# A causal token mix and a relu-squared MLP in split fp32: another opening, first relu on two engines, second x summed by TensorE

## Chip, cores and metric

The kernel runs on one core of one Trainium2 chip. The metric is the device time of one launch, in microseconds (us). Engines in the rows: PE is TensorE (PEld its weight loads), DVE VectorE, ACT ScalarE, POOL GpSimd, SP the engine that issues most DMAs.

## The reference

```python
w = softmax(weight_gen)                    # over the K = 7 taps, per token and head
attn[b, s, h, :] = sum_k w[b, s, h, k] * x[b, s - 6 + k, h, :]    # zeros ahead of each batch's start
h = attn @ w_in                            # 192 -> 2048
g = s * relu(h) ** 2 + b
out = g @ w_out                            # 2048 -> 192
```

There are 4 x 4096 tokens of 192 channels in 8 heads of 24; all arrays are float32.

## The kernel before

Each of the 128 partitions holds 128 consecutive tokens. The kernel takes 32 steps, each of 4 tokens of every partition: 512 columns, the moving side of all large products. Every fp32 operand is split into a high part (rounded by a copy) and a low part (value minus high), and a product is the sum of high x high, high x low and low x high.

**Token mix.** DVE makes softmax weights (`shift_weights`, exp on ACT, `normalise_weights`), seven products of x rows with weights (`taps`, L649) and six sums (`add_tap`, L664; the last, L667 and L668, writes `attn_a` and `attn_b`). Its result is x of the MLP. Step 0 is special: DVE writes seven products to `first_taps` (L624), and TensorE adds and transposes them in one (`sum_first_attn`, 16 transposes for each product, into PSUM banks `op`). The x of steps 1 and 2 is transposed by TensorE from `attn_a` and `attn_b` (12 transposes, L894 and L900), inside `second_product` of the step before; later ones by DVE and DMA. `lo_of_attn` and `hi_of_attn` split the transposed x.

**MLP.** A step has four groups g of four 128-row tiles of h. `first_product(i, g)` writes them to the four PSUM banks `hp`: 36 matmuls of 64 rows in 18 passes, the two 64-row halves of the array side by side. Banks come in two pairs q; ACT takes relu of a pair (L457, 1024 columns), squares it (L461), and ACT or DVE rounds it to `g_hi` (L468 even pairs, L476 odd pairs on ACT; L729, L732 on DVE); DVE subtracts for `g_lo` (`split_g`, L736). `second_product(i, g)` adds g x w_out to the banks `op` (L1028 high, L1035 low), four rounds n of four tiles j. TensorE's order is first_product(i, g), then second_product(i, g-1), the last one of a step after the next step's first first_product; step 0's last is done in two halves of two tiles (`half`), the first of them ahead of first_product(1, 0), with `column_sums` (ones x `wo_sums`, L1001) between.

**What orders the work.** The order on each engine is written out by hand (`first_step`, `second_step`, `step`); engines wait on semaphores. `relu_done`, `g_lo_ready`, `h_bank_left` (a bank pair has been written by its half of the array, the other may go on), `wo_lo_ready` and `g_used` are those that hold TensorE back in the opening. Input DMAs of step 0 are issued by SP and ACT at the start; POOL issues accumulating DMAs, one queue in order: four `sum_wo`, one `add_wo_to_lo(2)` that makes the low part of group 2 of w_out by adding w_out to its negated high part, and two `fold_sums` for `column_sums`.

Of the kernel before, what the change touches and what calls it, by code (L numbers as in the profile page):

```python
# [38 lines left out]
def mix_and_mlp(nc, x, weight_gen, moe_w_in, moe_w_out, moe_s, moe_b, out):  # L39
# [14 lines left out]
    DVE_TOK = STEP - 1  # L54
# [12 lines left out]
    with ExitStack() as ctx:  # L67
# [71 lines left out]
        pool_step = sem("pool_step")  # L139
# [8 lines left out]
        wo_lo_added = sem("wo_lo_added")  # L148
        wo_lo3_ready = sem("wo_lo3_ready")
# [13 lines left out]
        tap_ready = sem("tap_ready")  # L163
        sum_ready = sem("sum_ready")
# [15 lines left out]
        relu_done = sem("relu_done")  # L180
        square_done = sem("square_done")
# [32 lines left out]
        def first_block_b():  # L214
            return op[D2:P, 2:4, 0:STEP * D2].rearrange("p h (t c) -> p t h c", t=STEP)
# [15 lines left out]
        def store_last(queue, n, t):  # L231
            queue.dma_start(last_quarter_rows[:, n * PAIR:(n + 1) * PAIR, t * D:(t + 1) * D],
                            out_sb[t * Q:(t + 1) * Q, n * PAIR:(n + 1) * PAIR, :]).then_inc(last_stored, FETCH)

# [127 lines left out]
        def _(pool):  # L362


            for q in range(PAIR):
                zero_batch_start(nc.gpsimd, 0, q).then_inc(pool_zeroed, 1)
                pool.wait_ge(pool_zeroed, q + 1)
            nc.gpsimd.memset(ones[:, :], 1.0).then_inc(pool_step, 1)
            pool.wait_ge(pool_step, 1)
# [16 lines left out]
            def add_wo_to_lo(g):  # L386
                tiles = slice(g * GROUP, (g + 1) * GROUP)
                pool.wait_ge(wo_neg_ready, 1)
                pool.dma_start(wo[:, tiles, 1, :], w_out_tiles[:, tiles, :], accum_op=ALU.add).then_inc(wo_lo_added, FETCH)
# [10 lines left out]
            sum_wo(3)  # L400
            fold_sums(NG, 2)
# [24 lines left out]
        def _(act):  # L426
# [18 lines left out]
            def first_hi_of_attn_b():  # L445
                act.wait_ge(t_ready, 2)
                nc.scalar.activation(by_tile(xT2[D2:P, 0, :]), first_block_b(), ACT.Copy).then_inc(t_hi_ready, 1)
                act.wait_ge(t_hi_ready, 2)
# [41 lines left out]
            def first_step():  # L490
                exp_weights(1)
                relu(0, 0, True)
                square(0, 0)
                relu(0, 1, True)
                square(0, 1)
                hi_of_odd_g(1)
# [17 lines left out]
                hi_of_wo(3)  # L514
                act.wait_ge(sb_loaded, 2 * FETCH)
# [6 lines left out]
                hi_of_attn_b(1)  # L522

            def step(i, second=False, third=False, weights=True, last=False):
                if second:
                    exp_weights(2)
                else:
                    square(i - 1, PAIRS - 1)
                for q in range(PAIRS - 2):
# [40 lines left out]

            hi_of_w1(0)
            hi_of_wo(0)
            hi_of_wo(1)
            hi_of_attn_a(0, first=True)
            first_hi_of_attn_b()
            hi_of_w1(1)
# [16 lines left out]
        def _(dve):  # L593
# [21 lines left out]
            def first_step_taps():  # L615
# [3 lines left out]
                for k in reversed(range(K)):  # L619
                    if k == K - 2:  # L620
                        dve.wait_ge(x_halo_loaded[0], 2 * B * FETCH)
                        dve.wait_ge(pool_zeroed, PAIR)
                        dve.wait_ge(dve_zeroed, B - PAIR)
                    nc.vector.tensor_tensor(  # L624
                        first_taps[:, k, :, :].rearrange("p t (h g) -> p t h g", h=H),
                        x_in[:, 0, k:k + STEP, :].rearrange("p t (h g) -> p t h g", h=H),
                        w_soft[:, :, :, k].unsqueeze(3).to_broadcast([P, STEP, H, G]),
                        ALU.mult).then_inc(tap_ready, 1)

            def sums_before(i):  # L630
                return (K - 1) * (i - 1)

            def taps(i, parity, ks, x_count, halo=False, by_pe=False, after_pe=False):
# [22 lines left out]
                if K - 1 in ks:  # L656
# [14 lines left out]
            def parts_of_x(n, first=False):  # L671
                dve.wait_ge(sum_ready, (K - 1) * n)
# [29 lines left out]
            def lo_of_attn(i, first=False):  # L702
# [4 lines left out]
                if first:  # L707
# [395 lines left out]
```

## Time and profile before

| | us |
|---|---|
| median of 3 runs (1140.88 to 1141.27) | 1141.14 |
| the profiled execution | 1140.76 |
| its span, first to last instruction | 1139.0 |
| TensorE busy in the span | 1125.6 |
| VectorE busy | 916.5 |
| ScalarE busy | 721.9 |

The profiled execution is 1.76 us longer than its span. The matmuls' busy share counts overlapping instructions once; the weight loads lie beside them.

### The profile page before, as it was taken

What the parts mean: (1) busy time and instruction counts of PE and PEld (TensorE: products, weight loads), DVE (VectorE), ACT (ScalarE), POOL (GpSimd) and SP (SyncE); (2) the same over time, 40 slices, a digit from 0 to 9 for tenths busy, and PEclk for the clock granted to TensorE, in tenths of its full rate; (3) what the DMA queues carried; (4) which work ended last, traced back from release to release, by engine and by line L of the source; (5) the groups of instructions that cost most, each with busy time, mean ns of one, the idle gap of its engine ahead of it and who ended that gap; (6) DMA issues with size and microseconds to landing.
All of it is one profiled execution on the core that took longest, in us unless ns stands there. A gap on an engine that the chain in (4) does not pass through costs nothing.

```text
span 1139.0 us, 31522 instructions
## 1 busy us (share of the span) xinstructions
PE 1125.6 (99%) x12940; PEld 1117.1 (98%) x12940; DVE 916.5 (80%) x1101; ACT 721.9 (63%) x733; POOL 123.4 (11%) x79
## 2 busy tenths in 40 slices
PE   6999999999999999999999999999999999999998
PEld 5999999999999999999999999999999999999998
DVE  8889787778877788877888777888778887778834
ACT  6777665566566666665665666666656666666663
POOL 2100111110111101111001111011110011110111
PEclk9999999999999999999999999999999999999999
DMA  9412324333234243343332442433433334424121
GB/s 254 92 54 64 83 91 118 90 91 105 75 106 117 71 110 80 89 117 87 94 97 77 111 117 67 115 78 91 117 82 99 84 87 115 117 64 116 36 58 29
DMA packets 97416, 106.73 MB, mean 94 GB/s; under 512 B 7186, under 2 KB 77729, under 8 KB 97389
## 3 DMA queue, kind: packets, MB, share of 16 engines
q1 hardware_dynamic: 94437, 103.61, 34.9%
q0 software_dynamic: 2512, 2.26, 1.3%
q10 hardware_dynamic: 440, 0.47, 0.2%
q8 instruction: 20, 0.33, 0.1%
q14 instruction: 7, 0.06, 0.0%
HBM read 70.63 MB, written 35.39 MB: 93 GB/s over the span
## 4 chain that ended last, share of the span: by engine, by line
PE 95%; DVE 0%; issue 0%; DVEq 0%
PE hp L991 45%; PE op L1028 35%; PE op L1035 16%; DVE scratch L774 0%; DVE g_lo L736 0%; DVE scratch L770 0%; DVE attn_b L668 0%; DVE wo L699 0%; PE hp L1001 0%; PE hp L894 0%; PE hp L900 0%; DVE scratch L667 0%; DVEq L767 0%
## 5 line engine op out<-in xcount | busy, mean ns | idle before, releaser
L1028 PE MATMUL op<-wo,g_hi 64*128 64x384 f32 x4096 | 600.9, 356 | 0.4 <-DVE g_lo L736 0.3
L1035 PE MATMUL op<-wo,g_lo 64*128 64x192 f32 x4096 | 585.1, 247 | 0.0
L457 ACT ACTIVATE scratch<-hp 128x1024 f32<-128x1024 f32 x255 | 256.6, 1019 | 375.7 <-PE hp L991 374.3
L1035 PEld LDWEIGHTS op<-wo,g_lo 64*128 64x128 f32 x4096 | 493.9, 188 | 0.3
L1028 PEld LDWEIGHTS op<-wo,g_hi 64*128 64x128 f32 x4096 | 486.7, 184 | 1.4 <-issue 0.4
L736 DVE TENSOR_TENSOR g_lo<-scratch,g_hi 128x1024 fp32r<-128x1024 f32 x255 | 324.3, 1272 | 188.8 <-ACT g_hi L468 182.6
L991 PE MATMUL hp<-xT1s,w_hi 64*128 64x512 f32 x2048 | 345.8, 390 | 0.6 <-ACT xT1s L435 0.4
L461 ACT ACTIVATE scratch<-scratch 128x1024 f32<-128x1024 f32 x255 | 270.1, 1059 | 6.1
L991 PE MATMUL hp<-xT1s,w_lo 64*128 64x512 f32 x1024 | 227.7, 391 | 0.0
L991 PEld LDWEIGHTS hp<-xT1s,w_hi 64*128 64x128 f32 x2048 | 223.7, 184 | 4.0 <-PE hp L991 0.9
L649 DVE TENSOR_TENSOR tap<-x_in,w_soft 128x768 f32<-128x768 f32 x186 | 177.5, 955 | 3.2
L664 DVE TENSOR_TENSOR acc<-acc,tap 128x768 f32<-128x768 f32 x184 | 175.2, 952 | 1.2
L991 PE MATMUL hp<-xT2s,w_hi 64*128 64x512 f32 x1024 | 172.5, 389 | 0.0
L411 POOL TENSOR_TENSOR scratch<-scratch 128x768 f32<-128x768 f32 x30 | 55.5, 1850 | 965.6 <-DVE tap L649 905.9
L468 ACT ACTIVATE g_hi<-scratch 128x1024 fp32r<-128x1024 f32 x127 | 134.8, 1061 | 10.4
L991 PEld LDWEIGHTS hp<-xT1s,w_lo 64*128 64x128 f32 x1024 | 121.9, 185 | 1.2
L991 PEld LDWEIGHTS hp<-xT2s,w_hi 64*128 64x128 f32 x1024 | 119.9, 184 | 1.5 <-DVE xT2s L711 0.2
L991 PE MATMUL hp<-xT2s,w_lo 64*128 64x512 f32 x512 | 113.8, 391 | 0.0
L729 DVE CAST g_hi<-scratch 128x1024 fp32r<-128x1024 f32 x119 | 81.6, 685 | 2.7 <-PE op L1035 2.7
L991 PEld LDWEIGHTS hp<-xT2s,w_lo 64*128 64x128 f32 x512 | 60.8, 184 | 0.6
L415 POOL TENSOR_TENSOR scratch<-scratch,bias 128x768 f32<-128x768 f32 x30 | 55.6, 1853 | 4.3
L488 ACT ACTIVATE scratch<-op,s_col 128x1536 f32<-128x1536 f32 x30 | 46.0, 1532 | 0.1
(68 smaller groups left out, 270.7 us busy)
## 6 DMA issues: line engine op xcount, KB each, us to landing
x_in<-in_x SPq DMA_DIRECT2D x30, 960.0 KB, 4.9
x_bounce<-x_parts SPq DMA_DIRECT2D x116, 192.0 KB, 3.6
xT1s<-x_bounce SPq DMA_DIRECT2D x29, 512.0 KB, 3.8
xT2s<-x_bounce SPq DMA_DIRECT2D x58, 256.0 KB, 4.9
out<-scratch SPq DMA_DIRECT2D x124, 96.0 KB, 1.8
w_in<-in_weight_gen SPq DMA_DIRECT2D x32, 112.0 KB, 2.0
wo_raw<-in_moe_w_out SPq DMA_DIRECT2D x4, 384.0 KB, 6.8
wo_sums<-in_moe_w_out POOLq DMA_DIRECT2D x4, 384.0 KB, 7.8
```

The lines of the kernel that those rows point to most:

```text
L411: nc.gpsimd.tensor_tensor(out_sums[:, :, 0:D], out_sums[:, :, 0:D], out_sums[:, :, D:2 * D], ALU.add).then_inc(out_added, 1)
L415: nc.gpsimd.tensor_tensor(out_sb[:, :, :], out_sums[:, :, 0:D], bias[:, :].unsqueeze(1).to_broadcast([P, STEP, D]), ALU.add).then_inc(out_ ...
L457: nc.scalar.activation(r[:, b, :], hp[:, PAIR * b:PAIR * (b + 1), :], ACT.Relu).then_inc(relu_done, 1)
L461: nc.scalar.activation(r[:, q % 2, :], r[:, q % 2, :], ACT.Square).then_inc(square_done, 1)
L468: nc.scalar.activation(g_hi[:, q // 2 % 2, 0:PAIR, :], r[:, 0, :].rearrange("p (f n) -> p f n", f=PAIR), ACT.Copy).then_inc(g_hi_even_read ...
L649: nc.vector.tensor_tensor(product.rearrange("p t (h g) -> p t h g", h=H), x_in[:, parity, k:k + STEP, :].rearrange("p t (h g) -> p t h g", ...
L664: nc.vector.tensor_tensor(acc[:, :, :], acc[:, :, :], tap[:, k % 2, :, :], ALU.add).then_inc(sum_ready, 1)
L729: nc.vector.tensor_copy(g_hi[:, buf, tiles, :], pair).then_inc(g_hi_odd_ready, 1)
L736: nc.vector.tensor_tensor(g_lo[:, buf, tiles, :], pair, g_hi[:, buf, tiles, :].bitcast(F32), ALU.subtract).then_inc(g_lo_ready, 1)
L991: mm = nc.tensor.matmul(hp[:, j, :], w, xt, start=start, stop=stop)
L1028: nc.tensor.matmul(op[:, t, 0:2 * D], g_hi[rows[h], g % 2, j, t * P:(t + 1) * P], wo[rows[h], k, :, :].rearrange("p a d -> p (a d)"), star ...
L1035: mm = nc.tensor.matmul(op[:, t, 0:D], g_lo[rows[h], g % 2, j, t * P:(t + 1) * P], wo[rows[h], k, 0, :], start=False, stop=(k == FT - 1 an ...
```

## The change

Step 0: POOL writes `ones` first; TensorE multiplies ones by ones 14 times (two 64-row matmuls each) into `hp[:, 2:4]` before anything else. DVE splits product K-2 into tokens 1 to 3 (ahead of the wait for the halo rows) and token 0, and makes only two tokens of product 0; the other two tokens are 16 ScalarE activations of 24 columns, scaled by a column of `w_soft`. On ACT, `hi_of_wo(0)` goes behind `hi_of_w1(1)` and `hi_of_wo(1)` into the step. The wait for w1's low part moves from pass 0 to pass 1 of first_product(0, 0), whose passes are reordered. The first relu is split between ACT (bank 0) and DVE (bank 1); DVE rounds pairs 1 and 3 itself. Group 3 of w_out's low part goes the way of group 2 (ACT negates, POOL adds by DMA) in place of a DVE subtraction. second_product(0, 0) runs in two halves.

Step 1's x: DVE leaves out the last sum, and TensorE adds the last product by transposing both parts into the same banks (32 transposes). Step 1's first pair is rounded by DVE (`round_g`), its second by ACT, ahead of taps of step 2.

```diff
@@ POOL @@
+            nc.gpsimd.memset(ones[:, :], 1.0).then_inc(ones_ready, 1)
...
             def add_wo_to_lo(g):
                 tiles = slice(g * GROUP, (g + 1) * GROUP)
-                pool.wait_ge(wo_neg_ready, 1)
+                pool.wait_ge(wo_neg_ready, g - 1)
...
             sum_wo(3)
+            add_wo_to_lo(3)
             fold_sums(NG, 2)
             fold_sums(NG + 1, 1)
...
@@ ACT @@
             def first_step():
                 exp_weights(1)
-                relu(0, 0, True)
+                act.wait_ge(h_ready, 1)
+                nc.scalar.activation(r[:, 0, 0:N], hp[:, 0, :], ACT.Relu).then_inc(relu_done, 1)
+                relu(0, 1, True)
+                act.wait_ge(second_bank_relu_done, 1)
                 square(0, 0)
-                relu(0, 1, True)
                 square(0, 1)
-                hi_of_odd_g(1)
                 hi_of_w1(2)
                 relu(0, 2, True)
                 square(0, 2)
                 hi_of_g(0, 2, True)
                 relu(0, 3, True)
+                hi_of_wo(1)
                 hi_of_w1(3)
                 square(0, 3)
-                hi_of_odd_g(3)
...
                 hi_of_wo(3)
+                neg_of_wo(3)
...
@@ ACT @@
+            def first_products():
+                act.wait_ge(w_soft_ready, 1)
+                act.wait_ge(x_halo_loaded[0], 2 * B * FETCH)
...
+                for t in range(STEP - ACT_TOK, STEP):
+                    for h in range(H):
+                        last = nc.scalar.activation(first_taps[:, 0, t, h * G:(h + 1) * G], x_in[:, 0, t, h * G:(h + 1) * G], ACT.Copy,
+                                                    scale=w_soft[:, t, h, 0:1])
+                last.then_inc(act_tap_ready, 1)
...
@@ DVE @@
+                products(K - 1, 0, STEP).then_inc(tap_ready, 1)
+                products(K - 2, 1, STEP - 1)
+                dve.wait_ge(x_halo_loaded[0], 2 * B * FETCH)
...
+                products(K - 2, 0, 1).then_inc(tap_ready, 1)
+                for k in reversed(range(1, K - 2)):
+                    products(k, 0, STEP).then_inc(tap_ready, 1)
+                products(0, 0, STEP - ACT_TOK).then_inc(tap_ready, 1)
...
@@ DVE @@
             def first_step():
                 lo_of_attn(0, first=True)
                 shift_weights(1)
                 lo_of_w1(1)
+                relu_of_second_bank()
+                lo_of_wo(0, wo_lo_ready)
                 normalise_weights(1)
-                lo_of_wo(0, wo_lo_ready)
                 split_g(0, 0, True, own_rounding=True)
-                split_g(0, 1, True, rounded=True)
+                split_g(0, 1, True)
                 lo_of_w1(2)
-                lo_of_wo(1, wo_lo_ready)
                 taps(1, 1, range(0, 2), FETCH, halo=True, by_pe=True)
                 split_g(0, 2, True)
+                lo_of_wo(1, wo_lo_ready)
+                split_g(0, 3, True)
                 lo_of_w1(3)
-                split_g(0, 3, True, rounded=True)
...
-                lo_of_wo(3, wo_lo3_ready)
                 split_g(0, 6)
...
@@ second_step @@
-                taps(2, 0, range(0, 1), 2 * FETCH, by_pe=True)
+                round_g(1, 0)
                 first_output()
                 split_g(1, 0)
                 split_g(1, 1, rounded=True)
-                taps(2, 0, range(1, 4), 2 * FETCH, by_pe=True)
+                taps(2, 0, range(0, 4), 2 * FETCH, by_pe=True)
...
@@ PE @@
+            def sum_second_attn():
+                for n, part in enumerate((acc[:, :, :], tap[:, (K - 1) % 2, :, :])):
+                    for t in range(STEP):
+                        for h in range(2):
+                            last_a = nc.tensor.matmul(hp[:, h, t * D2:(t + 1) * D2], part[rows[h], t, 0:P], ident[rows[h], rows[h]],
+                                                      start=n == 0 and t == 0, stop=n == 1 and t == STEP - 1, is_transpose=True)
...
-                    order = [(A, False, (0, 2)), (B, False, (0, 2)), (A, False, (1,)), (B, False, (1,)), (A, True, (0, 2, 1)),
-                             (A_, False, every), (B, True, (0, 2, 1)), (B_, False, every)]
+                    order = [(A, False, (0, 2)), (B, False, (0, 2)), (A, False, (1,)), (A, True, (0, 2)), (B, False, (1,)),
+                             (A, True, (1,)), (B, True, (0, 2, 1)), (A_, False, every), (B_, False, every)]
...
-                    turns, a_done = (8, 14), 11
+                    turns, a_done = (8, 11), 14
...
-                        if n == 9:
+                        if n == 12:
                             pe.wait_ge(h_bank_left, 1)
...
+                            if first and g == 1:
+                                pe.wait_ge(second_bank_relu_done, 1)
...
+                        for half in (0, 1) if first and g == 1 else (None,):
+                            second_product(i, g - 1, first, transposes_next=(g == NG - 1 and transposes_next), half=half)
...
+            def warm_up():
+                pe.wait_ge(ones_ready, 1)
+                for n in range(WARM_UP):
+                    for h in range(2):
+                        nc.tensor.matmul(hp[:, 2 + h, 0:P], ones[rows[h], :], ones[rows[h], :], start=True, stop=True)
```

## Rows read from the trace of the kernel before

**Rows 1.** The page: busy time, share of the span and instructions of each engine.

```profile
PE 1125.6 (99%) x12940; PEld 1117.1 (98%) x12940; DVE 916.5 (80%) x1101; ACT 721.9 (63%) x733; POOL 123.4 (11%) x79
```

**Rows 2.** Stretches: from:to, length, busy us (count) by engine, PEclk, DMA.

```profile
60.00:1133.00 1073.00, 1072.94 (x12326) 1070.46 (x12324) 861.94 (x1022) 679.93 (x681) 111.09 (x60) 1.00 0.35 90
6.00:8.00 2.00, 0.67 (x13) 0.70 (x14) 1.15 (x2) 0.00 (x0) 0.00 (x0) 1.00 1.00 191
```

**Rows 3.** The chain in order of time: start, us, what (later stretch).

```profile
65.31 4.16 PE hp L991 x36
...
74.03 4.16 PE hp L991 x36
```

**Rows 4.** Timeline of VectorE, opening: start, us, instruction, idle before and its releaser.

```profile
8.00 5.30 DVE L624 TENSOR_TENSOR scratch<-x_in,w_soft 128x768 f32<-128x768 f32 x6 [0.82 <-DMA x_in<-in_x]
```

**Rows 5.** Timeline of TensorE and ScalarE, opening.

```profile
7.33 0.69 PE L910 MATMUL op<-ident,scratch 64*128 64x64 f32 x8 [7.33 <-DVE scratch L624]
...
12.53 0.42 PE L910 MATMUL op<-ident,scratch 64*128 64x64 f32 x8
...
13.86 0.60 ACT L435 ACTIVATE xT1s<-op 128x512 fp32r<-128x512 f32 x1 [1.41 <-PE op L910]
14.51 0.50 PE L991 MATMUL hp<-xT1s,w_hi 64*128 64x512 f32 x2 [0.43 <-ACT xT1s L435]
```

**Rows 6.** Groups of ScalarE by shape: count, busy us, mean ns.

```profile
L457 ACT ACTIVATE scratch<-hp 128x1024 f32<-128x1024 f32 x255 | 256.6, 1019 | 375.7 <-PE hp L991 374.3 <-DVE g_lo L736 1.4
L488 ACT ACTIVATE scratch<-op,s_col 128x1536 f32<-128x1536 f32 x30 | 46.0, 1532 | 0.1
```

**Rows 7.** Timeline, ScalarE: two activations one behind the other, and the next.

```profile
28.47 0.41 ACT L558 ACTIVATE w_hi<-w_raw 128x256 fp32r<-128x256 f32 x1
28.77 1.05 ACT L461 ACTIVATE scratch<-scratch 128x1024 f32<-128x1024 f32 x1
```

**Rows 8.** Timeline of TensorE and its weight loads, first_product(0, 0) and (0, 1).

```profile
18.70 0.30 PEld L991 LDWEIGHTS hp<-xT1s,w_hi 64*128 64x128 f32 x4 [0.49 <-PE hp L991]
...
19.51 0.62 PE L991 MATMUL hp<-xT1s,w_hi 64*128 64x512 f32 x4
...
21.08 0.30 PEld L991 LDWEIGHTS hp<-xT1s,w_hi 64*128 64x128 f32 x4 [0.46 <-ACT scratch L457]
```

**Rows 9.** Timeline of TensorE: second products and transposes at the end of step 0.

```profile
23.96 0.34 PE L1028 MATMUL op<-wo,g_hi 64*128 64x384 f32 x2
...
46.13 0.41 PE L894 MATMUL hp<-ident,scratch 64*128 64x64 f32 x8
...
46.96 0.44 PE L1028 MATMUL op<-wo,g_hi 64*128 64x384 f32 x2 [0.30 <-DVE g_lo L736]
```

**Rows 10.** Timeline of VectorE in step 0.

```profile
31.02 1.23 DVE L736 TENSOR_TENSOR g_lo<-scratch,g_hi 128x1024 fp32r<-128x1024 f32 x1 [0.86 <-ACT g_hi L476]
...
43.78 0.69 DVE L667 TENSOR_TENSOR scratch<-acc,tap 128x512 f32<-128x512 f32 x1
...
45.60 1.22 DVE L736 TENSOR_TENSOR g_lo<-scratch,g_hi 128x1024 fp32r<-128x1024 f32 x1
```

**Rows 11.** Timeline of POOL: its last DMAs of step 0.

```profile
34.01 1.39 POOL L380 DMA_DIRECT2D wo_sums<-in_moe_w_out  x1
41.69 0.88 POOL L384 DMA_DIRECT2D wo_sums<-wo_sums  x1 [6.29 <-DMA wo_sums<-in_moe_w_out]
44.99 0.85 POOL L384 DMA_DIRECT2D wo_sums<-wo_sums  x1 [2.42 <-DMA wo_sums<-wo_sums]
```

**Rows 12.** DMA issues, first 60 us: KB each, median us from issue to landing.

```profile
wo<-in_moe_w_out POOLq DMA_DIRECT2D x1, 384.0 KB, 5.2
```

**Rows 13.** Timeline, step 1: starts of second products, VectorE's splits.

```profile
61.06 0.44 PE L1028 MATMUL op<-wo,g_hi 64*128 64x384 f32 x2
...
74.96 2.35 DVE L736 TENSOR_TENSOR g_lo<-scratch,g_hi 128x1024 fp32r<-128x1024 f32 x2
...
78.03 0.34 PE L1028 MATMUL op<-wo,g_hi 64*128 64x384 f32 x2
```

More of the change, by code:

```diff
@@ L526, in step @@
                     exp_weights(2)
+                    relu(i, 0)
+                    square(i, 0)
+                    relu(i, 1)
+                    square(i, 1)
+                    hi_of_odd_g(1, i)
                 else:
                     square(i - 1, PAIRS - 1)
-                for q in range(PAIRS - 2):
+                for q in range(PAIR if second else 0, PAIRS - 2):
                     relu(i, q)
@@ L655, in taps @@
                         add_tap(i, k - 1, by_pe)
-                if K - 1 in ks:
+                if K - 1 in ks and not halo:
                     add_tap(i, K - 1, by_pe)
@@ L895, in transpose_attn_a @@
                 last.then_inc(t_ready, 1)
+            def sum_second_attn():
[4 more added lines that the diff above has]
+                                                      start=n == 0 and t == 0, stop=n == 1 and t == STEP - 1, is_transpose=True)
+                last_a.then_inc(t_ready, 1)
+                for n, part in enumerate((acc[:, :, :], tap[:, (K - 1) % 2, :, :])):
+                    for t in range(STEP):
+                        for h in range(2):
+                            last_b = nc.tensor.matmul(hp[:, 2 + h, t * D2:(t + 1) * D2], part[rows[h], t, D - P:D], ident[rows[h], rows[h]],
+                                                      start=n == 0 and t == 0, stop=n == 1 and t == STEP - 1, is_transpose=True)
+                last_b.then_inc(t_ready, 1)
             def transpose_attn_b():
@@ L1006, in second_product @@
                 n_before = i * NG + g
[L1007 removed]
+                halves_before = 0 if g == 0 else 1
+                bank_left, left = (first_half_bank_left, 2 * halves_before) if half == 0 else (op_bank_left, 2 * n_before)
                 if first and g < 2:
@@ L1039, in second_product @@
                         mm.then_inc(bank_left, 1)
-                    if transposes_here:
+                    if transposes_here and first:
+                        sum_second_attn()
+                    elif transposes_here:
                         transpose_attn_a()
@@ L1064, in step @@
                             pe.wait_ge(out_sums_ready, i - 1)
-                        second_product(i, g - 1, first, transposes_next=(g == NG - 1 and transposes_next))
+                        for half in (0, 1) if first and g == 1 else (None,):
+                            second_product(i, g - 1, first, transposes_next=(g == NG - 1 and transposes_next), half=half)
                     elif not first:
                         second_product(i - 1, NG - 1, half=1 if second else None)
+            def warm_up():
+                pe.wait_ge(ones_ready, 1)
+                for n in range(WARM_UP):
+                    for h in range(2):
+                        nc.tensor.matmul(hp[:, 2 + h, 0:P], ones[rows[h], :], ones[rows[h], :], start=True, stop=True)
+            warm_up()
             pe.wait_ge(ident_ready, 1)
```

95 lines of the change are left out of this document (55 added, 40 removed).

## The prediction

> **What bounds the kernel now.** I read the page's busy times first: TensorE is busy 1125.6 of 1139.0 us, VectorE 916.5 [rows 1]. Then busy time by stretch: from 60 to 1133 us TensorE is busy 1072.94 of 1073.00 us [rows 2], so nothing that another engine does there can shorten the time. In the chain, a first_product (18 passes, 36 matmuls) takes 4.16 us, 0.23 a pass, and the next group's begins 8.72 us later [rows 3], so a second_product takes 4.56. The change touches none of this; its gain is what TensorE stops waiting before 60 us, less any work added to it. So the timelines of the first 80 us decide, read engine against engine. TensorE starts on products of taps at 7.33, when VectorE has the first, and on first_product at 14.51 [rows 5]. From there on, four first_products and three second_products at full pace and the transposes would take 4 x 4.16 + 3 x 4.56 = 30.3 us and 0.5; it stands at 46.96 instead of 45.3 [rows 9].
>
> **Part 1, the opening.** VectorE waits 0.82 us for the halo rows and makes its last six products from 8.00 to 13.30 [rows 4], 0.88 apiece. Now three tokens of the second product lie in that wait (0.68 us by the element, from 7.1), the fourth costs 0.28 from 8.00, four whole products 3.52, and half of the last 0.48: end 12.36. That is 0.94 earlier, if nothing else is later. ScalarE, which waited then, has the other half: 16 activations of 24 columns from 8.00 on. No row has such a small one. Below: two plain activations with one behind the other are 0.30 us apart at 256 columns [rows 7], and 232 columns less would leave 0.10. The scale from a column adds something: 1532 ns for 1536 columns against 1019 for 1024 from PSUM [rows 6] is 0.09 more than 512 columns at 0.83 ns. So 0.19 each is what I take; above stands the whole 0.41 of 256 columns [rows 7]. At 0.19 they end at 11.1, w1's high part (0.94 for both pieces, the second 0.41 by rows 7) at 12.1, in time for VectorE's low part at 12.3 and for the high part of x at 12.92, which before ran at 13.86 [rows 5]. It is late from 0.25 apiece on. What it costs then is a rival below.
>
> The Trainium skill ("ScalarE: Activation LUTs", What ACT_TABLE_LOAD costs) gives an ACTIVATE 186 ns plus 0.833 per element, 93 more for a column operand, and an overlap of 93 back to back: as an estimate by it 0.21 apiece, end 11.3. Against small pieces stands "VectorE: DVE Perf Modes", The TRN2 errata, which has every small instruction pay its fixed latency: without overlap 0.30 apiece, end 12.8, and x's high part would be 0.8 late. The 0.30 spacing at 256 columns, which run 0.41 by themselves, speaks for overlap here.
>
> The products of ones lie in TensorE's wait until 7.33. The nearest rows for one are passes of 512 columns at 0.23; with twice the passes for full fp32 and half the clock, 14 pairs take from 2 to 6 us from 1.1 on, so they end before 7.3 and cost nothing; the upper end leaves 0.2. What they buy: the granted clock reads 1.00 (2.4 GHz) throughout, 6 to 8 us too [rows 2], but eight transposes took 0.69 us at 7.33 and 0.42 at 12.53 [rows 5], with nothing but transposes before. I trust the durations. At the slow pace sixteen take 16 x 0.055 = 0.88 us (0.055 is 64 columns at 1.2 GHz), just what VectorE needs for a product (0.88), so TensorE kept up with it. Worth: 0 to 0.2, taken 0, since the last product already came at the fast pace. Sum of part 1: first_product starts 13.57, -0.94.
>
> **Part 2, the first groups.** first_product(0, 0) took from 14.51 to 19.51, 5.00 us: two waits, of which the row of 18.70 is one, stand right behind the pass whose end they ask for [rows 8]. Now three passes lie between (passes 8 and 12, 11 and 15), so both waits go: 4.14 and 0.11 for the first pass. A new wait is late instead: first_product(0, 1) needs both halves of the first relu. The bank is done after pass 14, at 17.29; 512 columns on VectorE take 0.69 [rows 10], so 18.06, where TensorE comes at 17.82. Length 4.49, -0.51. Behind that relu on VectorE stand w_out's low part and the softmax of step 1, which nobody needs yet.
>
> first_product(0, 1) took 4.45 with a wait of 0.3 for the second relu [rows 8, 9]; that relu now runs 18.0 to 19.0, ahead of pass 6: -0.20, end 22.3. Squares follow at 20.0 and 21.0, VectorE's own rounding (under 0.9) and subtraction (1.22, rows 10), behind the softmax that it is in until 20.1, give g_lo at 22.3 and 24.3. second_product(0, 0) took 4.73 (23.96 to 28.69). Its first half finds g_lo there; its second half asks for the first's end and is issued right behind it, which cost about 0.25 at the like waits in rows 8: 0 to 0.3, taken 0.25, so 4.85, +0.12. TensorE is then 1.53 ahead. From there VectorE gains more than it is given: roundings of pairs 1 and 3 (0.7 each) and the half relu go on, two waits for ScalarE's rounding (0.86 the row at 31.02, and its like at 23.32), the last sum and w_out's low part (1.82 from 43.78 to 45.60, rows 10) go. Following both engines, g_lo of pairs 2 and 3 comes at 28.3 and 31.05 (needed 31.3), of 4 and 5 at 39.8 (needed 40.6), the last tap at 42.6, g_lo of pair 6 at 44.8.
>
> **Part 3, the second x.** 32 transposes in place of 12. Eight start 0.26 us apart, 0.033 each [rows 5]: 20 more are 0.65. Below, if halves of the array overlapped, 0.3; above, at the slow pace of 0.055, 1.1. Before, transposes and the wait behind them took 0.83 (46.13 to 46.96, rows 9), 0.30 of it for g_lo. Now 1.04 + 0.06, g_lo no longer late: +0.27. The sum that VectorE leaves out hides nowhere else: it is why g_lo is in time.
>
> **Part 4, step 1.** second_product(1, 0) waited 0.11 for g_lo (61.06, rows 13) and first_product(1, 1) 0.15 for the second relu. Both partners come earlier with the new order (g_lo by 1.7): -0.26. VectorE takes on one rounding, 0.69, and reaches the split of pairs 4 and 5 0.75 earlier than at 74.96, TensorE its second_product 1.5 earlier than 78.03 [rows 13]; the margin of 1.4 for the later pair shrinks to 0.7. It holds.
>
> **Part 5, POOL.** ScalarE negates group 3 of w_out at 38.7; POOL's adding DMA is issued at once and, at 5.2 us to landing [rows 12], is there at 44.0, needed at 45.7. Behind it in POOL's queue stand the two folds, which before were issued at 41.69 and 44.99 [rows 11] and landed 2.5 to 3.0 later; column_sums needs the last at 48.0. I cost it at 0; the cover is 0.5 to 1 us thin.
>
> **Sum:** -0.94 - 0.51 - 0.20 + 0.12 + 0.27 - 0.26 = -1.52. Against its own execution, 1140.76 (span 1139.0 and 1.76 around it), this gives 1139.24; the median of the runs is 0.38 above that execution, so 1141.14 - 1.5 = 1139.6.
>
> **Rivals.** *More.* No wait between halves (0.25), no late relu (0.24), transposes overlapping (0.35) and halo rows landing with VectorE's three tokens done (0.2) would add 1.0: 1138.6. For it: nothing in the trace excludes any; against it: each needs luck. *Given back.* VectorE is 0.2 to 0.5 later in each of the places where I leave it under 0.3 of cover, and its 0.7 in step 1 is gone; the lead shrinks to about 0.6: 1140.5. The trace has every margin above zero, but two of them under 0.3. *POOL's queue, the other side.* The 7.7 us that the sum before it took from 34.01 to 41.69 [rows 11], not 5.2, for the adding DMA: it lands at 46.4, the folds behind it at 49.4 and 52.1, and TensorE waits 0.7 and then 3.7 for column_sums: 1139.6 + 4.4 = 1144.0, slower. It decides from where the last fold lands after 48.0, and the time is over that of before from 49.5 on. For it: one queue in order, and the folds' data are tiny yet take 3 us each. Against: the 7.7 fell while two large DMAs ran together. *ScalarE's small activations* at 0.41 end at 14.6, w1's high part at 15.5, x at 15.5: the start slips 2.6 from 12.92, 1141.14 + 1.1 = 1142.2. *The clock.* If transposes kept the lower level, 5 us of first passes would run at half pace, 2.5 lost: 1142.1. The Trainium skill ("TensorE: Matmul & The Clock Gate", Part 4) says that transposes don't count for the clock; the fall from 0.69 to 0.42 among transposes alone disagrees [rows 5]. *That it doesn't do what it says:* the products of ones may change nothing at all; that is inside the forecast.
>
> **Numbers.** Forecast 0.50, more 0.16, given back 0.15, POOL 0.08, small activations 0.07, clock 0.04. What this kernel's measurement can tell is 0.2%, 2.3 us. Faster by that needs under 1138.9: all of "more", 0.16. Slower needs over 1143.4: most of POOL, 0.06. Same: 0.78. The range, 1138.2 to 1141.6, leaves out POOL, clock and small activations, and little else.
>
> **What would show it.** The first xT1s activation at 12.9; first_product at 13.6 and 4.5 long; 16 activations ending near 11.1; transposes of step 0's end within 1.1 us; TensorE's first half for group 3 at 45.5 to 45.7; column_sums without a wait; g_lo never the releaser of TensorE behind 50 us. It is wrong if TensorE waits for a DMA of POOL, if first_product starts after 14, or if VectorE releases TensorE in step 1.

## The result and the profile after

| | before | after |
|---|---|---|
| median of 5 runs, us | 1141.14 (1140.88 to 1141.32) | 1230.05 (1227.51 to 1230.86) |
| profiled execution, us | 1140.76 | 1230.05 |
| its span, us | 1139.0 | 1228.0 |
| mean granted TensorE clock | 1.00 | 0.96 |
| instruction packets (page, part 3, q8) | 20 | 137 |

The ratio is 1.0776, with an interval of 1.0761 to 1.0790: 7.8% slower. The prediction was wrong in sign and in size.

The page of after, first its busy times [rows 1], then the slices, where TensorE's busy share and clock were 9 in every slice from the second to the last but one, then the DMA queue that brings instructions (packets, MB, share) and the shares of the chain:

```profile
PE 1167.7 (95%) x13016; PEld 1148.3 (94%) x13016; DVE 919.7 (75%) x1102; ACT 722.7 (59%) x746; POOL 125.1 (10%) x80
...
PE   8999998999989899898998989989899898999998
PEclk9999998989989899898998989999899898998999
...
q8 instruction: 137, 2.24, 0.7%
...
PE 93%; issue 4%; DMA 1%; DVE 1%; ACT 0%; SPq 0%; POOL 0%; DVEq 0%
```

VectorE and ScalarE do the same work in the same time. TensorE now stands still for 60 us of its span, 13 before, and the loss is spread over the whole run. TensorE's waits (engine, line, releaser: us in total, times, longest) name what is new:

```profile
PE hp L1051 <- issue: 50.5, 26, 2.6
PE op L967 <- DVE scratch L645: 2.9, 6, 1.7
PE hp L1140 <- POOL ones L371: 1.1, 1, 1.1
PE hp L1061 <- DMA wo_sums<-wo_sums: 0.8, 1, 0.8
```

26 waits ahead of first_product that no engine and no DMA of data releases. The loop has 14 iterations (steps 3 to 30, two steps an iteration), so it jumps back 13 times. The first gap is at 188 us, ahead of step 5, the top of the second iteration; none stands at the top of the first, which is entered from above. So there are two gaps for each jump back. TensorE's timeline behind the first jump, 4 of its rows (start, us, tile, count, idle before it):

```profile
190.57 0.74 PE L1051 MATMUL hp<-xT1s,w_hi 64*128 64x512 f32 x4 [2.46 <-issue]
...
193.45 0.80 PE L1051 MATMUL hp<-xT2s,w_hi 64*128 64x512 f32 x2 [1.68 <-issue]
193.84 0.84 PE L1051 MATMUL hp<-xT2s,w_lo 64*128 64x512 f32 x2
194.26 1.26 PE L1051 MATMUL hp<-xT1s,w_hi 64*128 64x512 f32 x4
```

The same pair of gaps ends at 266.89 and 270.02 us (2.0 and 1.05), and at 343.23 and 346.38 (2.44 and 1.96). An iteration takes 76.3 us there, where eight groups took 8 x 8.72 = 69.8 [rows 3]. Busy time by stretch (bounds, length, PE, PEld, DVE, ACT, POOL, clock, DMA share, GB/s) shows the second half of the loss:

```profile
184.00:186.00 2.00, 2.00 (x33) 2.00 (x32) 0.00 (x0) 1.89 (x3) 1.86 (x2) 1.00 0.00 0
188.00:190.00 2.00, 0.11 (x3) 0.00 (x0) 1.97 (x3) 0.00 (x0) 0.00 (x0) 1.00 0.35 72
190.00:192.00 2.00, 1.20 (x8) 0.90 (x9) 2.00 (x3) 0.00 (x0) 0.00 (x0) 0.94 0.80 177
192.00:194.00 2.00, 0.55 (x3) 0.55 (x4) 1.97 (x3) 0.00 (x0) 0.00 (x0) 0.50 0.61 124
196.00:198.00 2.00, 2.00 (x12) 2.00 (x11) 0.00 (x0) 0.00 (x0) 0.00 (x0) 0.50 0.00 0
198.00:200.00 2.00, 2.00 (x23) 2.00 (x22) 0.00 (x0) 1.34 (x2) 0.00 (x0) 0.86 0.03 8
202.00:204.00 2.00, 2.00 (x31) 2.00 (x29) 1.22 (x2) 1.97 (x3) 0.00 (x0) 1.00 0.00 0
```

The granted clock still reads 1.00 throughout the first gap (188 to 190), falls within 190 to 192, as the second begins, and then reads 0.50 (1.2 GHz): from 196 to 198 TensorE is busy 2.00 of 2.00 us, but a pass takes 0.43 us until about 198.5 (rows above: 193.84, 194.26), against 0.23 [rows 3]. So the gaps come first and the lower clock behind them. Of the 89.0 us by which the span grew, 50.5 are standing still; most of the other 38.5 is work done at the lower level. A mean clock of 0.964 is 88 us at 0.50, 6.8 for each jump back, the second gap among them.

The opening of after, ScalarE, TensorE and VectorE, answers to [rows 4, 5, 8, 9]:

```profile
8.50 3.39 ACT L592 ACTIVATE scratch<-x_in,w_soft 128x24 f32<-128x24 f32 x16 [3.55 <-DMA x_in<-in_x]
...
13.34 0.60 ACT L442 ACTIVATE xT1s<-op 128x512 fp32r<-128x512 f32 x1 [0.62 <-PE op L967]
```

```profile
1.09 4.77 PE L1140 MATMUL hp<-ones 64*128 64x128 f32 x56 [1.09 <-POOL ones L371]
7.54 0.46 PE L967 MATMUL op<-ident,scratch 64*128 64x64 f32 x8 [1.68 <-DVE scratch L645]
...
13.99 0.50 PE L1051 MATMUL hp<-xT1s,w_hi 64*128 64x512 f32 x2 [0.44 <-ACT xT1s L442]
...
45.57 0.43 PE L942 MATMUL hp<-ident,acc 64*128 64x64 f32 x8
...
46.52 0.45 PE L1089 MATMUL op<-wo,g_hi 64*128 64x384 f32 x2
```

```profile
8.45 4.30 DVE L645 TENSOR_TENSOR scratch<-x_in,w_soft 128x192 f32<-128x192 f32 x6 [0.39 <-DMA x_in<-in_x]
```

Up to 46.5 us the change did what it was made to do. The 89 us come from somewhere that no row of the opening shows.

### The profile page after: what moved, and what is told of

It reads as the page before. It is cut to its first block, busy times and chain, and to the rows that moved or that the text cites. A ratio compares the mean times of both kernels' runs of the same rounds, so it can differ in the third digit from the quotient of the medians.

```text
span 1228.0 us, 31677 instructions
## 1 busy us (share of the span) xinstructions
PE 1167.7 (95%) x13016; PEld 1148.3 (94%) x13016; DVE 919.7 (75%) x1102; ACT 722.7 (59%) x746; POOL 125.1 (10%) x80
## 3 DMA queue, kind: packets, MB, share of 16 engines
q8 instruction: 137, 2.24, 0.7%
## 4 chain that ended last, share of the span: by engine, by line
PE 93%; issue 4%; DMA 1%; DVE 1%; ACT 0%; SPq 0%; POOL 0%; DVEq 0%
PE hp L1051 47%; PE op L1089 44%; PE op L1098 2%; DMA wo_sums<-wo_sums 1%; DMA x_in<-in_x 0%; DVE scratch L645 0%; SPq L230 0%; DVE scratch L815 0%; DVE scratch L811 0%; ACT g_hi L483 0%; ACT wo L582 0%; POOL wo L395 0%; ACT wo L577 0%; PE op L967 0%; DVE scratch L785 0%
## 5 line engine op out<-in xcount | busy, mean ns | idle before, releaser
L1089 PEld LDWEIGHTS op<-wo,g_hi 64*128 64x128 f32 x4096 | 565.7, 184 | 1.4 <-issue 0.7
L1098 PEld LDWEIGHTS op<-wo,g_lo 64*128 64x128 f32 x4096 | 564.9, 188 | 0.3
L1051 PE MATMUL hp<-xT1s,w_hi 64*128 64x512 f32 x2048 | 382.3, 406 | 30.7 <-issue 30.1
L1051 PEld LDWEIGHTS hp<-xT1s,w_hi 64*128 64x128 f32 x2048 | 261.4, 194 | 37.1 <-issue 33.7
L1051 PE MATMUL hp<-xT1s,w_lo 64*128 64x512 f32 x1024 | 260.0, 403 | 0.0
L1051 PE MATMUL hp<-xT2s,w_hi 64*128 64x512 f32 x1024 | 199.3, 411 | 20.4 <-issue 20.4
L1051 PEld LDWEIGHTS hp<-xT2s,w_hi 64*128 64x128 f32 x1024 | 141.4, 196 | 27.4 <-issue 23.7
L1051 PEld LDWEIGHTS hp<-xT1s,w_lo 64*128 64x128 f32 x1024 | 152.4, 193 | 2.3
L1051 PE MATMUL hp<-xT2s,w_lo 64*128 64x512 f32 x512 | 134.5, 413 | 0.0
L1051 PEld LDWEIGHTS hp<-xT2s,w_lo 64*128 64x128 f32 x512 | 79.2, 198 | 0.8
```

The lines of the kernel that those rows point to most:

```text
L1051: mm = nc.tensor.matmul(hp[:, j, :], w, xt, start=start, stop=stop)
L1089: nc.tensor.matmul(op[:, t, 0:2 * D], g_hi[rows[h], g % 2, j, t * P:(t + 1) * P], wo[rows[h], k, :, :].rearrange("p a d -> p (a d)"), star ...
L1098: mm = nc.tensor.matmul(op[:, t, 0:D], g_lo[rows[h], g % 2, j, t * P:(t + 1) * P], wo[rows[h], k, 0, :], start=False, stop=(k == FT - 1 an ...
```

## The experiments

**Theory.** The loop of TensorE's program is one piece of instruction memory, and its code is the same in both kernels. The opening ahead of it is longer: counted in the built programs, 2748 instructions of TensorE stand before the loop, 2595 before the change. The 153 more are 112 for the ones, 40 for the 20 transposes more and one wait. q8's packets are 16 KB each (2.24 MB / 137). I take an instruction as 64 bytes, so that a packet is a block of 256; e9 below bears this out, where some 1600 instructions more took 7 packets more. The loop's body is 1649 instructions, 6 blocks and 113: it touches 7 blocks or 8, depending on where in a block it starts. By my count it starts 35 into a block before, and 188 after; the theory is that with 8 blocks touched, the jump back finds its block gone. 137 - 20 = 117 more packets are 9 for each of the 13 jumps back; why 9 and not 8, no run shows. (My expectations below speak of 13 iterations; it is 14 iterations and 13 jumps back.) **Rivals.** What the change adds is itself the cause (the ones, the 32 transposes, the new order of VectorE); or the lower clock comes first and the gaps after it (against this speak the stretches above, and e6 below).

In the table, the start is my count; the true one lies higher by the same number in all (below). "Idle" is an instruction that waits for a semaphore long since reached, two such waits in each.

| run | kernel | start | packets | median us | ratio (interval) |
|---|---|---|---|---|---|
| e2 | before, 153 idle | 188 | 137 | 1241.32 | 1.0874 (1.0857 to 1.0890) |
| e3 | after, no ones | 76 | 20 | 1140.06 | 0.9990 (0.9981 to 0.9999) |
| e1 | after, 80 idle | 12 | 21 | 1145.19 | 1.0037 (1.0024 to 1.0051) |
| e4 | after, 40 idle | 228 | 21 | 1141.57 | 1.0004 (0.9994 to 1.0014) |
| e5 | after, 24 short pairs of ones | 12 | 21 | 1142.68 | 1.0013 (1.0004 to 1.0023) |
| e7 | after, 16 idle | 204 | 138 | 1243.12 | 1.0895 (1.0875 to 1.0916) |
| e6 | after, no ones, 52 idle | 128 | 137 | 1183.94 | 1.0377 (1.0357 to 1.0396) |
| e12 | after, body of 1521 | 188 | 20 | 1108.52 | 0.9715 (0.9686 to 0.9743) |
| e9 | after, steps 3 and 4 ahead of the loop | 6 | 27 | 1140.57 | 0.9996 (0.9987 to 1.0005) |
| e11 | before, the same | 109 | 44 | 1153.10 | 1.0106 (1.0084 to 1.0128) |
| e8 | after, no ones, x of step 1 as before | 36 | 20 | 1141.00 | 1.0000 (0.9991 to 1.0010) |
| e10 | e9, group 3 of w_out as before | 6 | 27 | 1139.92 | 0.9991 (0.9982 to 1.0001) |

**e1 and e2: idle instructions alone.** In e1, behind the ones of after; in e2, ahead of the first transposes of before (306 waits).

```diff
+            for _ in range(160):
+                pe.wait_ge(ident_ready, 1)
```

> The changed kernel with 80 idle instructions more on TensorE in the opening (160 waits on a semaphore that is long set, two to an instruction). Its steady loop is 1649 instructions long, and instructions come in blocks of 16 KB, 256 of 64 bytes. Theory A (place of the loop): before, the loop began at instruction 2595, 35 into a block, and touched 7 blocks; changed it begins at 2748, 188 into a block, touches 8, and they are fetched again in each iteration. With 80 more it begins at 2828, 12 into a block, 7 blocks: the 26 gaps and the lower clock behind them go, and the time is 1139 to 1141 us. Theory B (the products of ones spoil the clock or the array's state for good): stays at 1230. Theory C (one more adding DMA on POOL's queue slows the transfers): stays at 1230.

> The kernel before with 153 idle instructions on TensorE in the opening, and nothing of the change: its loop begins where the changed kernel's does, 188 into a block. Theory A: 1225 to 1235 us, about 137 instruction packets where there were 20, two gaps of about 2 us in each of 13 iterations. Theories B and C: 1141 us, at most 4 more if the idle instructions delay the opening.

With nothing of the change but 153 instructions that do nothing, before becomes as slow as after; with 80 more of them, after is within 0.4% of before. That is 4 us over the range that was expected, and lies in the opening: the idle instructions delay first_product to 19.50 us. e2's instruction queue and waits, before's line L991 being after's L1051:

```profile
q8 instruction: 137, 2.24, 0.7%
```

```profile
PE hp L991 <- issue: 50.8, 26, 2.5
PE op L910 <- issue: 20.3, 1, 20.3
```

The 26 waits and their 50.8 us are like after's 26 and 50.5. The wait of 20.3 is the idle instructions themselves, which delay first_product from 14.51 to 26.20: e2's 100 us over before are about 89 and that delay. The rivals that blame what the change adds fall with e2, which has neither ones nor transposes nor the new order.

**e3: the ones left out.**

```diff
-            warm_up()
```

> The changed kernel without the products of ones (112 instructions and a wait less). Its loop begins 76 into a block, 7 blocks. Theory A: 1139 to 1141 us; beside the run with 80 more instructions it shows what the products of ones are worth by themselves: my step says 0 to 0.2 us. Theory B: 1139 to 1141 too. Theory C: 1230.

The whole change but the ones is worth 0.1%, hardly clear of noise, and no "issue" stands among TensorE's waits. That the ones cost 90 us is true of this program and says nothing of ones: they are 112 of 153 instructions. e3 also tells what they are worth in the opening. Three rows of TensorE's timeline, two eights of transposes and the first pass:

```profile
7.34 0.69 PE L967 MATMUL op<-ident,scratch 64*128 64x64 f32 x8 [7.34 <-DVE scratch L645]
...
13.25 0.64 PE L967 MATMUL op<-ident,scratch 64*128 64x64 f32 x8
...
14.58 0.50 PE L1051 MATMUL hp<-xT1s,w_hi 64*128 64x512 f32 x2 [0.34 <-ACT xT1s L442]
```

Without ones the transposes keep the slow pace to the last, and first_product starts at 14.58, with them at 13.99; the halo rows landed alike (VectorE goes on at 8.46 and 8.45).

**e4, e5: the other edge of the block.** e4 is e1's edit with 80 waits; e5 narrows the ones to 64 columns and makes 24 pairs of them, which adds as many instructions as e1 did, but as matmuls.

```diff
-    WARM_UP = 14
+    WARM_UP = 24
...
-                        nc.tensor.matmul(hp[:, 2 + h, 0:P], ones[rows[h], :], ones[rows[h], :], start=True, stop=True)
+                        nc.tensor.matmul(hp[:, 2 + h, 0:D2], ones[rows[h], :], ones[rows[h], 0:D2], start=True, stop=True)
```

> The changed kernel with 40 idle instructions more on TensorE: the loop begins 228 into a block and touches 8 blocks. Theory A: 1225 to 1235 us, so that idle instructions do not cure anything by themselves. A rival to A, that any added instructions in the opening cure it (by delay): 1139 to 1141.

> The changed kernel with 24 products of ones of 64 columns in place of 14 of 128: 80 TensorE instructions more, and less array time, so nothing waits for them. The loop begins 12 into a block by my count, where idle instructions in the same number cured the loop but delayed the opening to 13.9 us. Place of the loop: no gaps, first_product at 13.6 to 14.1 as in the changed kernel, 1139.0 to 1140.2 us. Against the kernel without ones this shows what the ones are worth: by my step 0 to 0.2 us; by the first runs, where first_product started at 14.58 without and 13.99 with them, 0.6. The rival, that the ones are behind the slowness: over 1200.

e4 contradicts its expectation: 228 should have been slow, and was fast. Either the theory of blocks was false, or my count left out at least 28 instructions that stand ahead of the kernel's own, so that the loop of e4 had crossed into the next block. e6 and e7 were made to tell. e5 had no gaps, as expected, but took 1142.68 us where at most 1140.2 was expected, as its opening was late: the ones ran until the first transposes at 11.38 us, and first_product started at 16.75. Halving the columns did not halve them.

**e6, e7: two more starts.**

```diff
@@ e7 @@
+            for _ in range(32):
+                pe.wait_ge(ident_ready, 1)
@@ e6 @@
-            warm_up()
+            for _ in range(104):
+                pe.wait_ge(ident_ready, 1)
```

> The changed kernel without ones and with 52 idle instructions: the loop begins 128 into a block by my count of the program. Starts at 12, 35, 76 and 228 were fast, at 188 slow twice, which fits a window of slow starts 112 wide (256 less the 1649 - 1536 by which the loop exceeds six blocks, and one) that begins between 77 and 116, if the program stands 28 to 68 instructions further on than I count. Then 128 is slow: about 1225 to 1232 us, 137 instruction packets. If only starts near 188 were slow for another reason, it is at 1140 to 1142.

> The changed kernel with 16 idle instructions, 1.7 us that lie in TensorE's wait: the loop begins 204 into a block by my count. The slow window ends between 188 and 228, so this run halves it: slow (1225 to 1232) or fast (1139.5 to 1141), nothing between, with the instruction packets at 137 or 20 accordingly. A rival in which the cost grows with the distance from a border would give a time between.

The waits of e6, and then of e7:

```profile
PE hp L1051 <- issue: 30.8, 13, 2.7
```

```profile
PE hp L1051 <- issue: 64.5, 26, 2.9
```

Both have the packets that were expected (137 and 138), but neither time lies in its range: e6 is at 1183.94 and e7 at 1243.12, where 1225 to 1232 was expected. The cost depends on the start, not only on the number of blocks. In e6, without ones, there is one gap for each jump back; in e7 two, the second longer than after's. The chain of e7 at the top of an iteration (start, us, what):

```profile
187.82 2.48 issue
190.30 0.49 PE hp L1051
190.80 2.58 issue
193.38 5.70 PE hp L1051 x33
```

Against after's: 2.46, then 1.20 us of matmuls, then 1.68. The later the loop starts in its block, the sooner TensorE runs into the next border and the longer it stands there: no second gap from 128, 0.8 to 2.2 us from 188, 2.4 to 2.9 from 204. One offset fits after and e1 to e7: a start between my count + 28 (or e4 would be slow) and + 51 (or e7 would be fast). It was fitted to these runs; e12, e9 and e11 came later.

e6 also settles the rival of the clock. Its third gap is 2.49 us long, from 336.03, and the clock reads 1.00 all around it:

```profile
336.00:338.00 2.00, 0.03 (x2) 0.00 (x0) 1.97 (x3) 0.00 (x0) 0.00 (x0) 1.00 0.41 82
338.00:340.00 2.00, 1.47 (x12) 1.29 (x14) 2.00 (x3) 0.00 (x0) 0.00 (x0) 1.00 0.79 174
340.00:342.00 2.00, 2.00 (x20) 1.67 (x18) 1.97 (x3) 0.00 (x0) 0.00 (x0) 1.00 0.90 278
```

A gap needs no lower clock.

**e12: a shorter body, the same start.** The loop leaves out the matmuls of second_product's low part for tile j = 1, so that 128 instructions fewer are in its body; that part of g x w_out is missing from the output for the groups that the loop computes.

```diff
+                        if short and j == 1:
+                            continue
```

> The changed kernel whose loop leaves out, for one of the four tiles j of each second_product, the matmuls with g's low part (8 matmuls of 64 rows in each, 64 in an iteration, with their weight loads 128 instructions). The loop begins where the changed kernel's does, 188 into a block, but is 1521 instructions long and touches 7 blocks. If the number of blocks decides: 20 instruction packets or one or two more, no gaps, and about 1141 less 13 x 8 x 4 x 0.09 = 37 us, so 1100 to 1108. If the place of the start decides, whatever the length: gaps in each iteration, about 137 packets, 1185 to 1196.

```profile
q8 instruction: 20, 0.33, 0.1%
```

From the start that cost after 89 us, 7 blocks instead of 8 cost nothing: 20 packets, no "issue" among TensorE's waits, the clock's slices all 9. That the time is under before's is the work left out, about 0.09 x 32 x 14 = 40 us, less 10.1 us in which TensorE now waits for g_lo; for that wait, which was not foreseen, it is half a microsecond above the expected range. So whether it costs at all goes by the number of blocks that the body touches, not by the start as such; how much it costs goes by the start (e6, e7).

**e9, e11: the cure and its mirror.** Steps 3 and 4 are written out ahead of the loop; TensorE's matmuls are the same, only the start of the loop moves, in e9 from 188 to 6 of a block (1610 instructions by my count, as the steps written out have somewhat fewer than the body).

```diff
-            with pe.Fori(1, STEPS // 2 - 1) as j:
+            step(3, parity=1, xT_loads=1)
+            step(4, parity=0, xT_loads=1)
+            with pe.Fori(2, STEPS // 2 - 1) as j:
```

> The changed kernel with steps 3 and 4 of TensorE written out ahead of its loop, so that the loop (one iteration fewer) begins 6 into a block by my count instead of 188. No idle instruction, all of the change kept. Place of the loop: no gaps in it, no fall of the clock, first_product at 13.6 to 14.1, and the change's own worth appears: the milestones of the changed kernel up to 100 us were 0.3 us behind the kernel before, 0.6 ahead without the wait for column_sums, so 1139.5 to 1141.3 us. The prediction's sum would be 1139.6. If written-out steps cost fetches too: gaps in steps 3 and 4, over 1143.

> The kernel before, nothing changed but that steps 3 and 4 of TensorE are written out ahead of the loop. The loop then begins 109 into a block by my count, where 76 was fast and 128 slow with one gap for each iteration. By the place of the loop it is slow like the start at 128 (1184 less one iteration of 13, about 1180 us) if the window begins below 109, else it is at 1141; instruction packets tell which, and no time between the two. If the slowness belongs to the change and not to the place: 1141.

e9 is the change with all it adds, ones too, and fast: 27 packets, 20 and 7 for what is written out. These are read once, in sequence, and no gap stands at their borders. In e11 the same edit makes before slower, 1.1%, though by far less than a gap at each of its 12 jumps back would:

```profile
PE hp L991 <- issue: 6.9, 2, 3.8
```

Two jumps of 12 stood still, at 397 and 752 us. Its 44 packets are 17 more than e9's 27, again about 9 for each; I had expected all or none. Why the other ten did not is open: by the offset above, its start lies between 7 instructions ahead of where an eighth block is touched and 16 behind. Nor is the number of such jumps fixed: its two executions took 1150.47 and 1155.74 us, and 5 us is about what one more would cost. So near its edge, counting blocks doesn't tell the time.

**e8, e10: what the rest of the change is worth.** e8 is e3 with step 1's x summed by VectorE again (`lo_of_attn`, `taps` and the 12 transposes as before). e10 is e9 with group 3 of w_out's low part on VectorE.

```diff
@@ e10, beside e9's edit @@
-            add_wo_to_lo(3)
...
-                neg_of_wo(3)
...
+                lo_of_wo(3, wo_lo3_ready)
...
-                    pe.wait_ge(wo_lo_added[1], FETCH)
+                    pe.wait_ge(wo_lo3_ready, 1)
```

> The changed kernel without ones, and x of step 1 as before: VectorE adds the last product, TensorE transposes 12 times. The loop begins 36 into a block, fast. Against the kernel without ones alone: by my step the transposes are 0.65 us cheaper (1.0 to 0.4), but VectorE has 0.95 us more ahead of the split of pair 6, so TensorE waits 0.3 to 0.8 us for it behind them; sum -0.3 to +0.3, 1139.8 to 1140.4 us. If transposing sums is a clear loss: 0.5 faster than without ones. If it is a clear gain: 0.5 slower.

> As the kernel with steps 3 and 4 written out, and group 3 of w_out's low part by VectorE as in the kernel before (no negation on ScalarE, no third adding DMA on POOL). The folds no longer stand behind that DMA: the last is landed by 47.5 and column_sums does not wait (0.75 us in the changed kernel, 0 to 0.2 and 1.0 in others). VectorE waited 0.54 to 0.73 us for ScalarE ahead of the split of pair 6, so its 0.87 us cost TensorE 0 to 0.3. Against the written-out kernel -0.1 to -0.9 us: 1138.8 to 1140.5, under both kernels. If POOL's queue is not what column_sums waited for: no gain, or 0.3 slower.

TensorE's milestones, all from timelines (us; the difference from before in brackets):

| | before | e3 | e8 | e9 | e10 |
|---|---|---|---|---|---|
| first_product(0, 0) | 14.51 | 14.58 | 14.58 | 13.75 (-0.76) | 14.07 (-0.44) |
| second_product(0, 0) | 23.96 | 23.62 | 23.56 | 22.70 (-1.26) | 23.01 (-0.95) |
| transposes for step 1 | 46.13 | 46.04 | 45.90 | 45.06 (-1.07) | 45.35 (-0.78) |
| second_product(0, 3) | 46.96 | 47.01 | 46.72 | 46.02 (-0.94) | 46.31 (-0.65) |
| column_sums | 49.30 | 49.48 | 50.21 | 49.26 (-0.04) | 48.67 (-0.63) |
| the group of step 2 near 100 us | 100.43 | 100.33 | 101.03 | 100.09 (-0.34) | 99.43 (-1.00) |

POOL's DMAs in after, the last of them the fold that column_sums waits for, and TensorE's wait:

```profile
40.04 1.27 POOL L395 DMA_DIRECT2D wo<-in_moe_w_out  x1 [3.66 <-ACT wo L582]
40.84 1.36 POOL L390 DMA_DIRECT2D wo_sums<-wo_sums  x1
47.27 0.84 POOL L390 DMA_DIRECT2D wo_sums<-wo_sums  x1 [5.08 <-DMA wo_sums<-wo_sums]
```

```profile
49.82 0.59 PE L1061 MATMUL hp<-wo_sums,ones 64*128 64x192 f32 x4 [0.75 <-DMA wo_sums<-wo_sums]
```

The second fold, which waits for the first to land, is issued 6.4 us after it, behind the adding DMA; before, it was 3.3 us [rows 11]. In e10 no adding DMA stands between group 3's sum and the folds, and it is 4.5:

```profile
40.67 0.88 POOL L391 DMA_DIRECT2D wo_sums<-wo_sums  x1 [4.17 <-DMA wo_sums<-in_moe_w_out]
45.16 0.85 POOL L391 DMA_DIRECT2D wo_sums<-wo_sums  x1 [3.61 <-DMA wo_sums<-wo_sums]
```

There column_sums starts at 48.67 without a wait, 2.36 us behind second_product(0, 3) as before (2.34). In e9 and after it waited 0.7 and 0.75 (in e3, where TensorE itself comes later, not at all): what TensorE had gained was given back to a DMA. e10 keeps it, 1.1 us of span under before (1137.9), and is the fastest of the runs that do all the work; but its ratio of 0.9991, with an interval that reaches 1.0001, is not told apart from no change. e8 was 0.29 ahead of e3 at second_product(0, 3), as it has 20 transposes fewer, but waited 1.0 for the same fold, and 0.3 for g_lo, which is late when VectorE makes the last sum itself. At 1141.00 us it is 0.9 slower than e3 and above its expected range. Most of that is the fold: it took 3.6 us to land, 2.7 in e3, though issued 0.2 earlier. What the transposed sum is worth by itself, these two runs don't tell.

## Why the prediction was wrong, and where it was right

**The step that failed** is in its first paragraph: "from 60 to 1133 us TensorE is busy 1072.94 of 1073.00 us", "The change touches none of this". The first is a fact of before; the second was argued from the code, and only from what the instructions do. The change moved the loop in instruction memory, and behind each of its 13 jumps back TensorE stood still for 3.9 us on the mean (50.5 in all) and then worked at half the clock (most of 38.5 more). Next to these 89 us, which stood in none of the rivals, the error in the 1.5 us (below) is small. The page of before holds what would have asked the question: 20 packets on the instruction queue for a program whose loop alone is 7 blocks, run 14 times. So the loop was read once and stayed; a change that puts 153 instructions ahead of it has to be asked whether it still does.

The Trainium skill ("Runtime: NRT & Kernel Launch", Instruction fetch mechanics) says that TensorE's instruction memory holds 2048 instructions and is refilled in blocks of 256, that crossing into the next block is mostly hidden, and that a taken branch whose target isn't in the current window of two pages forces a fetch before execution goes on. The runs agree in part: packets are of 16 KB, blocks read in sequence show no gap (e9), and where eight blocks are touched the gaps stand behind the jump back. But not in the window: in before the loop jumps back over seven blocks, without a gap and without a packet (14 iterations, 20 packets for the whole program). Nor is the crossing hidden right behind a jump: that is after's second gap. The same section says that there is no instruction cache that benefits from spatial locality; for this loop that does not hold either, as far as its seven blocks stay, and the difference is 7.8%.

**Part 1, the opening.** Predicted -0.94, measured -0.76 (e9) and -0.52 (after). The halo rows landed later, at 8.45 in after and 8.21 in e9 against 8.00. VectorE took 4.30 us from there; the prediction's terms add up to 4.28 and an end at 12.28, where it wrote 12.36. The 16 activations took 3.39 us, 0.21 each, for 0.19 predicted: right, and the rival at 0.41 is out. The ones were taken at 0, with 0.2 as the most; they were worth 0.6 (14.58 without, in e3, 13.99 with, in after). I had read from [rows 5] that the last products came at the fast pace anyway. In before the pace changed at 12.5 us; in e3, with transposes alone ahead as well, the eight at 13.25 still took 0.64. What decides when it changes, no run here shows. With the ones ahead the eights took 0.41 to 0.47 from the first on in after, e7, e9, e10 and e12; but in e1 and e4, with idle instructions between, and in e5, with narrow ones right up to them, the first four took 0.60 to 0.70. So that ones bring the fast pace holds for the kernel as built, and is no rule. A clock rival was on the table (1142.1) and did not come: first_product runs at 0.23 a pass from its start, in e3 too.

**Part 2.** first_product(0, 0) took 4.75 (4.49 predicted, 5.00 before), (0, 1) 4.39 (4.25; 4.45), second_product(0, 0) 4.99 (4.85; 4.73). Signs right, each length forecast 0.1 to 0.3 too short. The wait for VectorE's half of the relu was foreseen at 0.24 and took 0.19, 18.74 us in after's timeline, so it is not what is missing; the 0.26 of the first is spread over its start and its passes, and no run divides it:

```profile
18.74 0.73 PE L1051 MATMUL hp<-xT1s,w_hi 64*128 64x512 f32 x4 [0.19 <-DVE scratch L785]
```

**Part 3.** The 32 transposes start eight by eight 0.25 apart, as predicted, and second_product follows 0.95 later (1.10 predicted, 0.83 before): right, +0.12.

**Part 4.** From column_sums to the group near 100 us TensorE took 51.13 us in before, 50.83 in e9 and 50.76 in e10, so step 1 lost 0.3 to 0.4 us (0.26 predicted), and nothing of VectorE or ScalarE releases TensorE from 50 to 100 us. Right.

**Part 5, POOL** was costed at 0 with "0.5 to 1 us thin" beside it. The rival came in small: the adding DMA did not take 7.7 us (5.2 in after), but the fold behind it 6.2 instead of 3.0, and TensorE waited 0.7 to 0.75 instead of 4.4. Forecast against before's span -1.52; e9 -0.4, e10 -1.1. Of the missing 1.1 in e9, 0.7 is this wait, a term put at nothing; the rest is part 1 and part 2.

So for a program whose loop stays in memory most steps of the opening were right, but the sum was too large: e9, all of the change, is at 1140.57, inside the recorded range and a third of the forecast gain, and the runs do not tell it apart from before (0.9987 to 1.0005). "Same" was the likeliest case at 0.78, so that e9 falls there says little for the sum. The time of after is outside the range by 88 us for one reason that the prediction never looked at.

## What to carry to other kernels

Before costing a change that adds or removes instructions ahead of a hardware loop, look at the instruction queue's packets on the page: if the loop is read once, count the instructions ahead of the loop and in it, and ask how many blocks of 256 the body touches before and after. Where that cost time here, TensorE had an "issue" releaser at the loop's top; writing an iteration out ahead of it, or a shorter body, moves it, and some idle instructions ahead of it show the dependence in one or two runs. Leave a margin: one start near the edge (e11) stood still now and then. And a gain ahead of a DMA that TensorE waits for is worth nothing until that DMA is earlier as well.

## What the runs showed of the hardware

- TensorE's loop of 1649 instructions costs nothing where it touches 7 blocks and 3.8 to 9.0% where it touches 8 (e6, e7); one start near the edge (e11) cost 1.1%, and why only 2 of its 12 jumps back stood still is open. That one block's place is kept free for reading ahead would explain 7 against 8; no run shows it.
- The gaps are not the whole price: 50.5 of 89 us in after, 64.5 of 102 in e7, 30.8 of 43.8 in e6. In after the granted clock is 0.50 for about 6.8 us behind each jump; in e6, with one gap, for 1.8 on the mean (mean clock 0.990 against 0.964), and not at all behind some of its gaps, as at 336 us.
- An idle wait instruction is not free on TensorE: 153 of them delayed e2's first transposes from 7.33 to 20.30 us, 80 of them e1's to 13.85.
- 56 matmul records of ones took 4.77 us in after, and 4.8 to 6.3 in six other runs with the same instructions; in e5, 96 records with half the columns took 10.5. Half the columns did not shorten a record.
